# Blank rows in slot order, row splits placed between weight pieces, and planning operations moved behind gates in a fused attention and mixture-of-experts kernel

## What was changed

Blank rows: SyncE used to write those of experts 1 to 7 in one go ahead of the rows of slot 2. Now the start row of each is worked out by slot (two more small VectorE operations in `plan_order`), the blank rows of one slot are written just ahead of that slot's row load, and that load waits for the blank rows of its own slot and the earlier ones.

Row splits: VectorE used to split all four pieces of the second matrix of the second expert, and then the first column of the rows of slot 2. Now column 0 goes ahead of the first of these pieces, column 1 ahead of the second and column 2 ahead of the third.

Planning: the constants of GpSimd and the first plan of VectorE used to stand at the head of the last group's step; they now stand behind hidden steps 2 and 4.

```diff
-            def pad(e, done):
-                to = bass.ds(sp.value_load(pad_row_i[0:1, e:e + 1], min_val=0, max_val=E * REG), P)
+            def pad(s, done):
+                to = bass.ds(sp.value_load(pad_row_i[0:1, s:s + 1], min_val=0, max_val=E * REG), P)
                 sp.dma_start(routed[to, :], pad_rows).then_inc(done, 16)
...
             load_rows(sp, 1, all_scattered)
             load_slot(1, range(RING))
-            for e in range(1, E):
-                pad(e, pads_out)
             for k in range(1, E):
                 s = k + 1
 
                 def rows_free():
                     sp.wait_ge(toks_kept, s)
                     sp.wait_ge(x_turned, s * KC)
-                    if k == 1:
-                        sp.wait_ge(pads_out, 16 * (E - 1))
+                    sp.wait_ge(pads_out, 16 * k)
 
                 if k > 1:
                     load_slot(k, range(RING))
+                pad(s, pads_out)
                 load_rows(sp, s, rows_free)
                 load_slot(k, range(RING, EPC))
...
             def step(b, half, G, ahead):          # GpSimd
-                if not ahead:
-                    plan_constants()
                 for f in range(1, FC):
                     if ahead:
                         attention(*att_of(b, half, f - 1))
                     hidden_step(G, f)
+                    if not ahead and f == 2:
+                        plan_constants()
...
+                plan_link(ve.scalar_tensor_tensor(out=pad_f, in0=slot_e, scalar=float(REG), in1=slot_n, op0=ALU.mult, op1=ALU.add))
+                ve.tensor_copy(pad_row_i[:, 1:LAST + 1], pad_f)
...
             def step(b, half, G, ahead):          # VectorE
-                if not ahead:
-
-                    plan_first()
                 for f in range(1, FC):
                     hidden_step(G, f)
+                    if not ahead and f == 4:
+                        plan_first()
...
-            split_expert(range(2, EPC), EW, 1)
+            split_expert(range(2, W1P), EW, 1)
+            for i in range(W1P, EPC):
+                if i - W1P < KC:
+                    rows_lo(2, i - W1P)
+                split_piece(i, EW, 1)
             for k in range(E):
                 s = k + 1
-                if k + 1 < E:
-                    if k > 0:
-                        dve.wait_ge(o_psum, s * KC)
-                        split_expert(range(W1P, EPC), (k + 1) % 2 * EW, k + 1)
+                if 0 < k < E - 1:
+                    dve.wait_ge(o_psum, s * KC)
+                    split_expert(range(W1P, EPC), (k + 1) % 2 * EW, k + 1)
                     rows_lo(s + 1, 0)
                 for i in range(W1P):
                     if k + 2 < E:
                         if i == 0:
                             dve.wait_ge(eh_psum, (s + 1) * EC)
                         split_piece(i, k % 2 * EW, k + 2)
-                    if k + 1 < E and i < KC - 1:
+                    if 0 < k < E - 1 and i < KC - 1:
                         rows_lo(s + 1, i + 1)
```

More of the change, by code:

```diff
@@ L183, in fused_kernel @@
                         ("slot_e", LAST), ("slot_n", LAST), ("got", E), ("got_step", E), ("chunks_e", E), ("redo", 1),
-                        ("first", 2), ("cols", LAST * CT), ("here", LAST * CT), ("rows_s", LAST * CT), ("end_e", 2 * E)):
+                        ("first", 2), ("cols", LAST * CT), ("here", LAST * CT), ("rows_s", LAST * CT), ("pad_f", LAST), ("end_e", 2 * E)):
             small[name] = small_room[:, at:at + n]
@@ L191, in fused_kernel @@
         first_f, got_step = small["first"], small["got_step"]
+        pad_f = small["pad_f"]
         cols, here_s, rows_s = (small[name].rearrange("p (s t) -> p s t", t=CT) for name in ("cols", "here", "rows_s"))
@@ L212, in fused_kernel @@
         at += 1 + (LAST + 1) * (CT + 1)
-        pad_row_i = int_room[:, at:at + E]
-        assert at + E <= DM
+        pad_row_i = int_room[:, at:at + LAST + 1]
+        assert at + LAST + 1 <= DM
         toks = Z[:, :, :, :].rearrange("p a q d -> p (a q d)").bitcast(I32)[:, 0:(LAST + 2) * CT]
@@ L1394, in step @@
                     dve.wait_ge(place_step, (G * TPG + 2) * 4 + 3)
-                    ve.tensor_copy(pad_row_i, filled[0:1, :]).then_inc(pads_ready, 1)
+                    ve.tensor_copy(pad_row_i[:, 0:1], filled[0:1, 0:1]).then_inc(pads_ready, 1)
                     scale(G, half, 2)
```

## The program it belongs to

```python
def _attn_ref(r, k, v, w, u):            # batch 4, heads 8, sequence 768, head dim 48
    for t in range(S):
        kt, vt, rt = k[:, :, t], v[:, :, t], r[:, :, t]
        cur = einsum('bhd,bhe->bhde', u[None] * kt, vt)
        y[:, :, t] = einsum('bhd,bhde->bhe', rt, state + cur)
        state = w[None, :, :, None] * state + einsum('bhd,bhe->bhde', kt, vt)

def _moe_ref(x, w_gate, w_val, w_out):   # 3072 tokens, width 384, hidden 1536
    gate = 1.0 / (1.0 + np.exp(-(x @ w_gate)))
    return gate * (x @ w_val) @ w_out

def _moe2_ref(x, expert_emb, tau, w1, w2):   # 8 experts, hidden 1024
    logits = normalized(x) @ normalized(expert_emb).T / tau
    expert_idx = argmax(logits, axis=1)
    gate_w = softmax(logits)[arange(N), expert_idx]
    for e in range(E):
        mask = expert_idx == e
        out[mask] = gate_w[mask, None] * (maximum(x[mask] @ w1[e], 0) @ w2[e])
# reference: attention -> _moe_ref -> _moe2_ref
```

## Baseline

| | before |
|---|---|
| time, median of 3 | 820.45 us |
| the profiled execution: its own time, its span | 821.44 us, 819.7 us |
| TensorE matmuls busy | 793.3 us (97%) |
| VectorE, ScalarE, GpSimd busy | 448.2, 275.7, 369.8 us |
| mean granted TensorE clock of the span | 0.979 |
| granted clock 590 to 595, 600 to 610, 612 to 614 us | 1.00, 0.50, 1.00 |
| TensorE busy 602 to 604 us | 0.00 of 2 us |
| hidden product of slot 1 ends; that of slot 2 starts | 593.30 us; 614.65 us |
| four transposes at 604.8 us; at 611.3 us | 1.11 us; 0.44 us |
| the four row tiles of slot 2 are first there at | 595.88 us |

### Profiler output for the unedited kernel

How to read it: one execution, slowest core, us unless ns; L and a number is a source line. 1 busy time by engine, 2 the same in 40 slices (tenths; PEclk the granted TensorE clock), 3 DMA queues, 4 the chain that set the end, 5 groups by cost and what they waited for, 6 DMA issues and landing times.

```text
span 819.7 us, 18112 instructions
## 1 busy us (share of the span) xinstructions
PE 793.3 (97%) x7340; PEld 765.6 (93%) x7340; DVE 448.2 (55%) x1103; ACT 275.7 (34%) x582; POOL 369.8 (45%) x388
## 2 busy tenths in 40 slices
PE   6899999999999999999999999999979999999996
PEld 6789999999999999999999999999879999999996
DVE  5667665455456545546455545238467646766740
ACT  1334232232233213223323213344515335434441
POOL 3577354436417515615534542323316246336533
PEclk8799999999999999999999999999969999999999
DMA  9944213202302212211320200321665435443301
GB/s 269 304 152 143 62 49 97 65 27 84 91 31 89 62 51 80 80 41 57 95 61 34 91 2 21 107 76 42 194 206 179 155 110 171 161 149 133 112 24 53
DMA packets 78582, 82.06 MB, mean 100 GB/s; under 512 B 5419, under 2 KB 76209, under 8 KB 78496
## 3 DMA queue, kind: packets, MB, share of 16 engines
q1 hardware_dynamic: 72464, 69.39, 27.4%
q0 software_dynamic: 3344, 9.65, 3.2%
q10 hardware_dynamic: 2688, 1.84, 0.8%
HBM read 69.63 MB, written 11.49 MB: 99 GB/s over the span
## 4 chain that ended last, share of the span: by engine, by line
PE 85%; DVE 5%; issue 3%; POOL 2%; DMA 2%; SPq 1%; ACT 1%; ACTq 0%; POOLq 0%; DVEq 0%
PE ps L1575 36%; PE ps L1596 17%; PE ps L1641 11%; PE ps L1664 11%; PE ps L1497 2%; PE ps L1680 2%; PE ps L1520 2%; PE ps L1504 1%; PE ps L1528 1%; PE ps L1604 1%; DMA rk_in<-in_k 1%; PE ps L1690 1%; PE ps L1534 1%; DVE weights L1234 1%; POOL weights L714 1%
## 5 line engine op out<-in xcount | busy, mean ns | idle before, releaser
L1575 PE MATMUL ps<-x_groups,weights 128*128 128x384 f32 x1728 | 318.4, 339 | 3.3 <-POOL weights L714 1.8
L1575 PEld LDWEIGHTS ps<-x_groups,weights 128*128 128x128 f32 x1728 | 299.1, 189 | 5.9 <-issue 2.3
L743 POOL TENSOR_TENSOR hT<-gate,hT 128x384 fp32r<-128x384 f32 x96 | 104.8, 1095 | 131.5 <-ACT hT L877 126.1
L1596 PE MATMUL ps<-weights,hT 128*128 128x392 f32 x864 | 160.8, 344 | 0.0
L1596 PEld LDWEIGHTS ps<-weights,hT 128*128 128x128 f32 x864 | 152.5, 188 | 0.4
L794 POOL TENSOR_TENSOR hT<-first_room,hT 128x256 fp32r<-128x256 f32 (+8 forms) x72 | 80.3, 1120 | 118.3 <-ACT hT L953 117.9
L1249 DVE TENSOR_TENSOR gate<-ps,gate 128x384 f32<-128x384 f32 x96 | 53.5, 557 | 129.6 <-PE ps L1575 122.4
L1641 PE MATMUL ps<-x_groups,weights 128*128 128x256 f32 (+8 forms) x648 | 112.4, 331 | 0.0
L1641 PEld LDWEIGHTS ps<-x_groups,weights 128*128 128x128 f32 x648 | 106.0, 189 | 1.9 <-ACT x_groups L943 0.2
L1664 PE MATMUL ps<-hT,weights 128*128 128x256 f32 (+7 forms) x576 | 106.9, 343 | 0.8 <-POOL hT L794 0.6
L1664 PEld LDWEIGHTS ps<-hT,weights 128*128 128x128 f32 x576 | 98.1, 198 | 3.2 <-POOL hT L794 1.6
(11 more groups left out here) (228 smaller groups left out, 930.6 us busy)
## 6 DMA issues: line engine op xcount, KB each, us to landing
staged<-in_moe_w SPq DMA_DIRECT2D x32, 384.0 KB, 4.0
h_f<-in_moe_w SPq DMA_DIRECT2D x16, 384.0 KB, 5.0
A_room<-in_moe_w SPq DMA_DIRECT2D x16, 384.0 KB, 4.9
rk_raw<-in_rt SPq DMA_DIRECT2D x21, 256.0 KB, 3.5
rk_raw<-in_kt SPq DMA_DIRECT2D x21, 256.0 KB, 3.8
weights_room<-routed SPq DMA_DIRECT2D x27, 192.5 KB, 2.6
v_in<-in_v SPq DMA_DIRECT2D x22, 192.0 KB, 2.3
rk_in<-in_r SPq DMA_DIRECT2D x21, 192.0 KB, 2.4
```

The source lines that it names most:

```text
L743: g.tensor_tensor(hT_lo[:, f, :], gate[:, f % 2, :], hT_hi[:, f, :].bitcast(F32), ALU.subtract).then_inc(hlo_ready, 1)
L1575: ins = te.matmul(ps[:, bank[f % 2], 0:GT], wt[:, c, fs], x[:, half, c, :], start=(c == 0 and m == 0), stop=(c == KC - 1 and m == 2))
L1596: ins = te.matmul(ps[:, BX2[i], 0:XW], h[:, f, ts], wt[:, f, :], start=(f == 0 and m == 0), stop=(f == FC - 1 and m == 2))
```

## On the chip

Run time went down by 0.89%.

| | before | after |
|---|---|---|
| time, median of 8 runs | 820.89 us | 812.99 us |
| the profiled execution: its own time, its span | 821.44, 819.7 us | 813.46, 811.7 us |
| ratio, 95% interval | | 0.9911 (0.989 to 0.9933) |
| mean granted TensorE clock of the span | 0.979 | 0.987 |

The kernel is faster by 7.9 us between the medians, 5.5 to 9.0 us by the interval (0.0110 and 0.0067 of 820.9). 13.1 us were forecast, and 812.99 lies above the range.

A forecast was written before the change was run, and what follows sets the result against it. The prediction took TensorE to bound the kernel: 6.8 us of idleness, 4.8 us of half clock and 1.5 us from the planning sum to 13.1 us, so 807.4 us, with a range of 804.8 to 811.5 us.

The forecast's parts named there:

- all that follows is matmuls at full clock, so the gain should reach the end: After slot 2, TensorE was to run only full-clock matmuls, so the whole 13.1 us would reach the kernel's end.
- the gain at slot 2: At slot 2: 2.6 us row wait and 4.2 us first-column wait go (6.8 us), plus 4.8 us of half clock.
- the rival, that short matmuls and not the waits bring the clock down: Around slot 2, the clock falls all the same because of short matmuls, leaving some 812 us; no separate chance given.
- the 4.36 us of the first 24 output matmuls before: Between the slot 2 waits: these matmuls take 2.66 us at full clock, so 1.7 us of half clock goes.
- the wait that the planning cost: At the head of the last group, the gate product stands behind the planning; moving that behind later gates returns 1.5 us.
- the two new operations of the plan cost nothing on the path: In the plan, two new small operations cost some 0.3 us of VectorE, off the path.
- what VectorE delays is needed only a hidden product later: Weight splits that VectorE now delays behind TensorE's progress are needed only a whole hidden product later; no size given.
- some 17 us: At each slot, rows are issued some 17 us before they are turned, so later blank rows come out of slack.
- The rival of the prediction, blank rows on TensorE's path in every slot at 831 us: Six later row loads each wait about 3.9 us for blank rows, 23 us in all; slower by over 0.5%: 0.02.

## Looking back

### Why the prediction was right about the direction and wrong about the size

The forecast was 807.4 us, with 804.8 to 811.5 us as its range; the kernel took 812.99 us against 820.89 us before.

**What made the kernel faster.** Before, TensorE waited 2.59 us at slot 2 for the rows and 4.15 us for the split of their first column, and behind each it ran slower: the granted clock was 0.64 from 596.29 to 600.60 us and 0.50 from 605 to 611 us. Both waits and the slow stretches are gone, which is 11.61 us between two traces. With all blank rows written at once again the first wait was back at 2.59 us, and with the old order of row splits the second was back at 4.16 us.

**The main cause of the difference from the forecast.** The step that failed is "all that follows is matmuls at full clock, so the gain should reach the end". Of the 13.8 us by which TensorE was ahead at the hidden product of slot 2, 5.85 us were given back one slot later: it waited 2.85 us for VectorE to split the first column of the rows of slot 3, and the transposes (1.12 instead of 0.60 us) and the 24 matmuls behind the wait (7.55 instead of 5.11 us) partly ran at half clock, another 3.0 us. With that one split moved ahead of the four weight pieces that stood before it, and nothing else, the wait was gone, the clock stayed at 1.00, the span fell from 811.7 to 806.0 us and the median to 809.18 us (ratio 0.9859, 0.9833 to 0.9884, against 0.9911, 0.989 to 0.9933, of the whole change).

**Right: the gain at slot 2.** It was forecast as 6.8 us of idleness and 4.8 us of half clock, 11.6 us together. The traces show 11.61 us between the second hidden block of slot 1 and the hidden product of slot 2. It was right also that the clock would stay up when the waits went: each 24 output matmuls of that stretch take 2.91 us, and the rival, that short matmuls and not the waits bring the clock down, did not come. That sum and trace agree to the hundredth is luck, though. One term was read from two views: the 4.36 us of the first 24 output matmuls before are a figure of the timeline, where the same work at full clock takes 2.91 us, and it was set against 2.66 us of the chain. The term is 1.45 us and not 1.7, and the sum then some 11.4 us.

**Right: the wait that the planning cost.** 1.5 us were forecast for moving it behind later gates, and 1.47 us came back as a wait for the gate product when it was put back alone. Over the whole stretch up to the transposes of slot 1 the kernel gained 1.88 us. That these 1.5 us reach the end of the changed kernel is not shown: with the planning put back the median was 814.28 us (0.9912, 0.9881 to 0.9942), and in the traces the part from the last group to the end was only 0.25 us longer, as the matmuls behind the wait at slot 3 were less slow in that execution.

**Wrong: the two new operations of the plan cost nothing on the path.** They were put at some 0.3 us, in slack. In the trace they take 0.71 us, from 570.35 to 571.06, in the chain that releases the row load of slot 1 and the weight loads behind it. TensorE reached slot 1 3.51 us earlier, those loads went only 2.78 us earlier (574.87 against 577.65), and VectorE's first piece came 2.10 us earlier (578.75 against 580.85). TensorE then waited 0.78 us for VectorE at the low part of slot 1's rows, and 1.29 us of the lead were gone by the second hidden block. How much of the 1.29 us is due to the two operations was not tried on its own; the same wait was 0.34 to 0.77 us in the six experiments, which all have the two operations.

**Wrong: what VectorE delays is needed only a hidden product later.** That was true of the pieces themselves, but not of what stands behind them. A split piece frees its room for the next load. The third column of slot 2 was placed ahead of the third piece, and VectorE stood 2.45 us for it, because ScalarE, ahead of the same column, had stood 1.27 us for the store of slot 0 (until 598.91 us). The third and fourth piece were split from 600.29 on; their rooms released two loads at 602.00 and 603.46; SyncE's queue then held the blank rows (604.93), the addresses and the row load of slot 3 (608.14), and only at 610.80 the loads of the second matrix of the third expert. These landed at 616.00, and VectorE took 7.0 us for the four of them. With the third column moved behind the last piece those loads went at 607.38, the wait fell to 1.14 us, the clock did not fall, and the kernel took 809.54 us (ratio 0.9869, 0.9838 to 0.99, which overlaps the 0.989 to 0.9933 of the whole change). The forecast had compared the row loads with when they are needed, found some 17 us, and never followed the weight loads behind them or the row split that stands behind those weights.

The Trainium skill, in "PSUM — Partial Sum Buffer", section "Engine vs sequencer instructions", says that the queues of ScalarE, VectorE and GpSimd are strictly first in, first out. The trace agrees: VectorE stood 2.45 us at the third column of slot 2 although weights for the piece behind it had been sent for at 587.34, and in the kernel with the column moved it began that piece at 596.44, straight after the second.

**The parts do not add up.** With the old row order put back alone the kernel took 814.24 us (0.9912, 0.9889 to 0.9936), and with all blank rows at once again 814.83 us (0.9925, 0.9901 to 0.9949); the whole change gives 0.9911 (0.989 to 0.9933). Without the row order TensorE waits 4.16 us at slot 2 and not at all at slot 3. With all blank rows at once it waits 2.59 us at slot 2 and 0.99 us at slot 3. One wait replaces the other, because the loads for slot 3 are released by a chain that the change moved forward by less than TensorE: 3.85 us (610.80 against 614.65) where TensorE gained 13.83 us.

**The rival of the prediction, blank rows on TensorE's path in every slot at 831 us, did not come.** SyncE did wait for blank rows to land once, 2.5 us at slot 2: they were sent at 577.69, landed some 5.6 us later, and the row load went at 583.55. These are SyncE's wait and its rows in the changed kernel:

```profile
SPq L632 <- DMA routed<-gate: 2.5, 1, 2.5
```

```profile
577.69 0.37 SPq L618 DMA_DIRECT2D routed<-gate  x1
583.55 1.90 SPq L472 DMA_DIRECT2D weights_room<-routed  x4
```

That wait was off TensorE's path, as TensorE found the rows there when it came at 590.92. None of the six later row loads waited for blank rows. At slot 3 SyncE was still making the addresses of the row load 2.6 us after it had sent them, and from slot 4 on it waited for TensorE to turn the rows of the slot before. (With the old row order the wait at slot 3 was 1.8 us, also without a wait of TensorE.) The cost of the blank rows themselves is 1.5 us of SyncE's queue at slot 3, from 603.84 to 605.31. With those of slots 3 to 8 sent one slot earlier the kernel took 812.67 us (0.9886, 0.986 to 0.9912), not told apart from the changed kernel; TensorE's wait at slot 3 was 2.67 us, and ScalarE waited 2.78 us for the store instead of 1.27 us.

**How well the sum is known.** The difference between the two profiled executions, 8.0 us, holds 1.63 us from the first 50 us of the span, where the change has no part. What the two traces put down to the change is 1.88 - 1.29 + 11.61 - 5.85 = 6.35 us. The start differs in the same way among the experiments: the last group's first hidden block began at 502.41 to 502.66 us in three of them and at 504.05 to 504.46 us in the other three. Counted from there to the end of the span, one execution each:

| kernel | us |
|---|---|
| before | 315.3 |
| changed | 308.9 |
| changed, old row order | 308.7 |
| changed, all blank rows at once | 308.3 |
| changed, planning at the head of the group | 309.1 |
| changed, blank rows one slot earlier | 309.0 |
| changed, third column of slot 2 behind the last piece | 304.6 |
| changed, first column of slot 3 ahead of the pieces | 303.4 |

Only the two edits that bring the split of slot 3 forward shorten the changed kernel here by more than 1 us.

### What to carry to other kernels

When a wait on the busiest engine is taken away, follow the next use of every queue that the fix makes wait, not only whether its own result is in time: a split that is delayed in slack also frees a buffer late, and the load behind it, and what stands behind that load in the next engine's program order. Work out how far each feeding chain moves forward, and compare it with how far the busy engine does; where the chain moves less, by more than the slack it had, a new wait takes part of the gain back. In a queue that runs in order, put what the busy engine waits for next ahead of large work that it needs much later, and look for the same pattern in its next repetition: here the change cured it at slot 2, and slot 3 then showed it.

### What the runs showed of the hardware that was not expected

- A wait does not have one price in clock. Behind 2.85 us of idleness, the same 24 matmuls took 7.55 us in one execution and 6.66 us in another, against 5.11 us at full clock; behind 2.67 us they took 7.58 us; behind 0.99 and 1.14 us they took 5.11 and 5.10 us. So the same 2.85 us cost between 1.6 and 2.4 us more in these matmuls. The Trainium skill, in "TensorE: Matmul & The Clock Gate", section "What's actually happening", says that the granted rate follows how busy the engine has recently been; the trace agrees in that both 2.85 us waits are followed by slow matmuls and the 0.99 and 1.14 us ones are not.
- Long before the change acts, two executions can differ by 1.6 us: 36 matmuls at 34 us of the span took 8.07 us in one and 6.48 us in the other.
- VectorE's copies and subtractions of pieces of 128x768 do not have one price. In the changed kernel the copy of a piece of the first matrix took 0.94 or 0.95 us each time from 578 to 755 us, and that of a piece of the second matrix, with as many elements, from 0.55 to 1.51 us; the subtraction took 0.96 us or up to 1.91. The four pieces ahead of the split that TensorE waited for took 7.0 us (616.00 to 622.95), and 6.1 us in the kernel with the column of slot 3 first (617.78 to 623.84); nearly all of that is one copy of 1.51 instead of 0.56 us. GpSimd's product that overlaps the slow copy (from 616.87) took 1.75 us, where the seven before it took 1.15 to 1.19. What slows them was not tried.
